# Making the second batch's first channel operands and its sums during the first batch

### What is the reference?

```python
def channel_stage(x, g_ln, w_ch1, w_ch2):
    mu = np.mean(x, axis=-1, keepdims=True)
    var = np.mean((x - mu) ** 2, axis=-1, keepdims=True)
    xn = (x - mu) / np.sqrt(var + 1e-06) * g_ln
    ch = np.maximum(xn @ w_ch1, 0.0) @ w_ch2
    return (x + ch).astype(np.float32)
```

### What was edited?

Buffers of their own hold operands 0 and 1 of batch 1 (`BHlate`, `BLlate`) and its last two sums (`Tlate`). GpSimd makes batch 1's first three sums after pairs 1, 2 and 3 of batch 0, and the fourth before pair 7. ScalarE and VectorE make operands 0 and 1 between pairs 6 and 7; the other five stay in pair 7.

```diff
         P1s, U2s, U3s, U4s, C11s, C21s, C22s, C12s = (put(n, [P, C], F32) for n in (
             "P1s", "U2s", "U3s", "U4s", "C11s", "C21s", "C22s", "C12s"))
+        Tlate = [put("Tlate0", [P, 2, C], F32)]
         assert cursor[0] <= end_a
+        EARLY = 2
+        cursor[0] = base_late
+        BHlate, BLlate = ([put(f"{n}late{i}", [P, 2, C], F32R) for i in range(EARLY)] for n in ("BH", "BL"))
+        Tlate.append(put("Tlate1", [P, 2, C], F32))
+        assert cursor[0] <= base_raw
         assert end_b <= nc.sbuf_usable_end, (end_b, nc.sbuf_usable_end)
 
 
...
+        def t_of(b, n):
+
+            return Tsum[n % 2] if b == 0 or n < 2 else Tlate[n - 2]
+
+        def operand_of(b, i):
+
+            return (BHlate[i], BLlate[i]) if b > 0 and i < EARLY else (BH[i], BL[i])
+
         def pt(n, j):
...
-            def t_sums_12(b):
+            def t_sum_1(b):
 
                 pool.wait_ge(xn_copied, 2 * KD * (b + 1))
                 if b > 0:
                     pool.wait_ge(b_lo, PRODUCTS * b)
-                nc.gpsimd.tensor_tensor(Tsum[0][:, :, :], block_of(0, 1), block_of(0, 0), ALU.subtract).then_inc(t_sum, 1)
+                nc.gpsimd.tensor_tensor(t_of(b, 0)[:, :, :], block_of(0, 1), block_of(0, 0), ALU.subtract).then_inc(t_sum, 1)
+
+            def t_sum_2(b):
+
                 pool.wait_ge(t_sum, 4 * b + 1)
-                nc.gpsimd.tensor_tensor(Tsum[1][:, :, :], block_of(1, 1), Tsum[0][:, :, :], ALU.subtract).then_inc(t_sum, 1)
-
-            def t_sums_34(b):
-
-                pool.wait_ge(b_lo, PRODUCTS * b + 4)
-                nc.gpsimd.tensor_tensor(Tsum[0][:, :, :], block_of(1, 1), block_of(0, 1), ALU.subtract).then_inc(t_sum, 1)
-                nc.gpsimd.tensor_tensor(Tsum[1][:, :, :], block_of(1, 0), Tsum[1][:, :, :], ALU.subtract).then_inc(t_sum, 1)
+                nc.gpsimd.tensor_tensor(t_of(b, 1)[:, :, :], block_of(1, 1), t_of(b, 0)[:, :, :], ALU.subtract).then_inc(t_sum, 1)
+
+            def t_sum_3(b):
+
+                if b == 0:
+                    pool.wait_ge(b_lo, 4)
+                nc.gpsimd.tensor_tensor(t_of(b, 2)[:, :, :], block_of(1, 1), block_of(0, 1), ALU.subtract).then_inc(t_sum, 1)
+
+            def t_sum_4(b):
+
+                pool.wait_ge(t_sum, 4 * b + 2)
+                nc.gpsimd.tensor_tensor(t_of(b, 3)[:, :, :], block_of(1, 0), t_of(b, 1)[:, :, :], ALU.subtract).then_inc(t_sum, 1)
 
...
             w2(0, 0, 16)
             w1_low(0, 0)
             w1_low(1, 1)
             channel_pair(1, 1, 16)
+            t_sum_1(1)
+            channel_pair(2, 0, 32)
+            t_sum_2(1)
+            channel_pair(3, 1, 32)
+            t_sum_3(1)
             for b in range(B):
                 g0, l0 = NPR * b, NPR // 2 * b
-                with pool.Fori(1 - b, NPR // 2 - 1) as j:
+                with pool.Fori(2 * (1 - b), NPR // 2 - 1) as j:
                     for s in range(2):
                         channel_pair(g0 + 2 * j + s, s, 16 * (l0 + j + 1))
                 channel_pair(g0 + NPR - 2, 0, 16 * (l0 + NPR // 2))
                 if b == 0:
-                    t_sums_12(1)
+                    t_sum_4(1)
                 channel_pair(g0 + NPR - 1, 1, 16 * (l0 + NPR // 2), more=b < B - 1)
-                if b == 0:
-                    t_sums_34(1)
...
-
+            def product(b, s, i, a):
+
+                high, low = operand_of(b, i)
                 for k in range(2):
                     cols = slice((2 * a + k) * P, (2 * a + k + 1) * P)
                     last = three(bank[:, H_BANK + (s + i) % 2, 0:C], W1H[s][:, cols], W1L[s][:, cols],
-                                 BH[i][:, k, :], BL[i][:, k, :], k == 0, k == 1)
+                                 high[:, k, :], low[:, k, :], k == 0, k == 1)
...
 
-                if b > 0:
+                if b > 0 and i >= EARLY:
                     act.wait_ge(p_mm, PRODUCTS * (NPR * b - 1) + i + 1)
                 if i in T_SUM:
                     act.wait_ge(t_sum, 4 * b + T_SUM[i] + 1)
-                    rounded(BH[i][:, :, :], Tsum[T_SUM[i] % 2][:, :, :], b_hi)
+                    rounded(operand_of(b, i)[0][:, :, :], t_of(b, T_SUM[i])[:, :, :], b_hi)
                 else:
-                    rounded(BH[i][:, :, :], block_of(*T_BLOCK[i]), b_hi)
+                    rounded(operand_of(b, i)[0][:, :, :], block_of(*T_BLOCK[i]), b_hi)
...
                 prepare(0)
-                if operands:
-                    operand_hi(b + 1, 0)
...
                         normalise(B - 1, t)
-                if operands:
-                    operand_hi(b + 1, 1)
...
                 channel_pair(b, g + NPR - 2, 0, 16 * (l + NPR // 2))
+                if b < B - 1:
+                    for i in range(EARLY):
+                        operand_hi(b + 1, i)
                 channel_pair(b, g + NPR - 1, 1, 16 * (l + NPR // 2 + 1), more=b < B - 1, operands=b < B - 1)
...
             def operand_low(b, i):
 
                 dve.wait_ge(b_hi, PRODUCTS * b + i + 1)
+                high, low = operand_of(b, i)
                 if i in T_SUM:
-                    src = Tsum[T_SUM[i] % 2][:, :, :]
+                    src = t_of(b, T_SUM[i])[:, :, :]
                 else:
                     src = block_of(*T_BLOCK[i])
-                nc.vector.tensor_tensor(BL[i][:, :, :], src, f32(BH[i][:, :, :]), ALU.subtract).then_inc(b_lo, 1)
+                nc.vector.tensor_tensor(low[:, :, :], src, f32(high[:, :, :]), ALU.subtract).then_inc(b_lo, 1)
...
                 if operands:
-                    for i in range(3):
+                    for i in range(EARLY, 3):
                         operand_low(b + 1, i)
...
                 channel_pair(b, g + NPR - 2, 0, 16 * (l + NPR // 2))
+                if b < B - 1:
+                    for i in range(EARLY):
+                        operand_low(b + 1, i)
                 channel_pair(b, g + NPR - 1, 1, 16 * (l + NPR // 2 + 1), more=b < B - 1, operands=b < B - 1)
```

More of the change, by code:

```diff
@@ L691, in _ @@
                 split_piece(n)
-            t_sums_12(0)
-            t_sums_34(0)
+            t_sum_1(0)
+            t_sum_2(0)
+            t_sum_3(0)
+            t_sum_4(0)
             pool.wait_ge(s_mm, 2 * KU * B)
@@ L910, in xn_transposes @@
                 last.then_inc(xn_tr, 1)
-            def product(s, i, a):
+            def product(b, s, i, a):
+                high, low = operand_of(b, i)
                 for k in range(2):
@@ L982, in channel_pair @@
                     pe.wait_ge(b_lo, PRODUCTS * b + 1)
-                product(s, 0, 0)
+                product(b, s, 0, 0)
                 meanwhile(0)
@@ L987, in channel_pair @@
                     pe.wait_ge(b_lo, PRODUCTS * b + 2)
-                product(s, 1, 1)
+                product(b, s, 1, 1)
                 meanwhile(1)
@@ L993, in channel_pair @@
                     pe.wait_ge(b_lo, PRODUCTS * b + 3)
-                product(s, 2, 4)
+                product(b, s, 2, 4)
                 meanwhile(2)
@@ L998, in channel_pair @@
                     pe.wait_ge(b_lo, PRODUCTS * b + 4)
-                product(s, 3, 3)
+                product(b, s, 3, 3)
                 meanwhile(3)
@@ L1004, in channel_pair @@
                     pe.wait_ge(b_lo, PRODUCTS * b + 5)
-                product(s, 4, 5)
+                product(b, s, 4, 5)
                 meanwhile(4)
@@ L1009, in channel_pair @@
                     pe.wait_ge(b_lo, PRODUCTS * b + 6)
-                product(s, 5, 2)
+                product(b, s, 5, 2)
                 meanwhile(5)
@@ L1014, in channel_pair @@
                     pe.wait_ge(b_lo, PRODUCTS * b + 7)
-                product(s, 6, 6)
+                product(b, s, 6, 6)
                 meanwhile(6)
```

### Where does the old version spend its time?

One profiled execution on the slowest core, in us unless ns is written; L12 is line 12 of the kernel. 1 busy time (PEld: TensorE's weight loads), 2 busy tenths in 40 slices (PEclk: granted clock), 3 DMA queues, 4 the chain that ended last, 5 costly groups with the idle time before them and its releaser, 6 DMA issues.

```text
span 644.6 us, 11798 instructions
## 1 busy us (share of the span) xinstructions
PE 630.3 (98%) x3564; PEld 566.6 (88%) x3564; DVE 455.6 (71%) x857; ACT 325.5 (50%) x712; POOL 370.9 (58%) x343
## 2 busy tenths in 40 slices
PE   6999999999999999999999999999999899999997
PEld 3899999999999989998899988889888688898886
DVE  5999999999999728347455896755557986555534
ACT  3888888988889725123442456322224323222210
POOL 7676889999988327300010645755577846566520
PEclk9999999999999999999999999999999999999999
DMA  6868767677654115200000110311121061111002
GB/s 186 272 195 217 188 170 224 184 184 195 166 156 117 44 47 193 83 0 1 2 0 1 66 66 7 125 66 65 65 66 66 17 213 66 67 65 65 1 1 98
DMA packets 29694, 64.59 MB, mean 100 GB/s; under 512 B 4504, under 2 KB 14232, under 8 KB 29656
## 3 DMA queue, kind: packets, MB, share of 16 engines
q1 hardware_dynamic: 28152, 58.62, 30.4%
q0 software_dynamic: 1344, 5.51, 2.8%
q10 hardware_dynamic: 160, 0.00, 0.0%
HBM read 48.62 MB, written 4.67 MB: 83 GB/s over the span
## 4 chain that ended last, share of the span: by engine, by line
PE 88%; DVE 7%; issue 2%; ACT 1%; DVEq 0%; ACTq 0%
PE bank L716 19%; PE bank L717 19%; PE bank L718 19%; PE bank L767 10%; PE bank L781 5%; PE bank L735 5%; PE bank L783 5%; PE bank L736 5%; DVE BL L1431 2%; PE bank L742 1%; DVE bn L1368 1%; DVE gate L1582 1%; PE bank L908 1%; DVE negated L1315 0%; DVE PTl L1330 0%
## 5 line engine op out<-in xcount | busy, mean ns | idle before, releaser
L1330 DVE SCALAR_TENSOR_TENSOR PTl<-bank,PTh 128x384 fp32r<-128x384 f32 x192 | 97.9, 551 | 6.3 <-ACT PTh L1061 5.3
L1315 DVE TENSOR_SCALAR_CACHE_REDUCE negated<-bank 128x768 bf16<-128x768 f32 x96 | 91.9, 958 | 14.6 <-PE bank L736 11.5
L1061 ACT ACTIVATE PTh<-bank 128x384 fp32r<-128x384 f32 x192 | 84.2, 493 | 17.3 <-PE bank L767 16.4
L1066 ACT ACTIVATE Pe<-bank,neg_max 128x768 f32<-128x768 f32 x96 | 87.2, 909 | 7.9 <-DVE negated L1315 7.7
L767 PE MATMUL bank<-cst,Pe 128*128 128x128 f32 x576 | 81.1, 276 | 0.9 <-DVE PTl L1330 0.9
L716 PE MATMUL bank<-BH,W1H 128*128 128x384 f32 x224 | 76.3, 341 | 3.8 <-DVE C11s L1462 2.2
L716 PE MATMUL bank<-W2H,Hh 128*128 128x512 f32 x192 | 76.2, 397 | 1.0 <-DVE Hl L1468 1.0
L767 PEld LDWEIGHTS bank<-cst,Pe 128*128 128x128 f32 x576 | 65.9, 140 | 12.3 <-DVE PTl L1330 3.7
L717 PE MATMUL bank<-W2L,Hh 128*128 128x512 f32 x192 | 76.3, 398 | 0.0
L718 PE MATMUL bank<-W2H,Hl 128*128 128x512 f32 x192 | 76.1, 396 | 0.0
L718 PE MATMUL bank<-BH,W1L 128*128 128x384 f32 x224 | 75.5, 337 | 0.0
(11 more groups left out here) (158 smaller groups left out, 1466.4 us busy)
## 6 DMA issues: line engine op xcount, KB each, us to landing
w_pair<-w_ch SPq DMA_DIRECT2D x16, 1024.0 KB, 4.9
q_raw<-qqT SPq DMA_DIRECT2D x16, 384.0 KB, 3.3
k_raw<-kkT SPq DMA_DIRECT2D x16, 384.0 KB, 3.8
v_raw<-v SPq DMA_DIRECT2D x16, 192.0 KB, 2.8
Xun<-OT SPq DMA_DIRECT2D x32, 96.0 KB, 2.8
Rden<-rden_rows SPq DMA_DIRECT2D x16, 192.0 KB, 3.7
out<-Y SPq DMA_DIRECT2D x12, 256.0 KB, 2.0
qk_raw<-qqT SPq DMA_DIRECT2D x15, 192.0 KB, 3.2
```

The costliest lines, as they stand in the source:

```text
L1066: nc.scalar.activation(Pe[n % 2][:, :].rearrange("p (c n) -> p c n", c=2), bank[:, 2 * (n % 2):2 * (n % 2) + 2, 0:C], ACT.Exp, bias=neg_ma ...
L1315: nc.vector.tensor_scalar(halves(negated[:, :]), bank[:, 2 * (n % 2):2 * (n % 2) + 2, 0:C], -SCALE, NO_MATCH, ALU.mult, ALU.min, accum_out ...
L1330: nc.vector.scalar_tensor_tensor(out=PTl[m][part], in0=pt(n, j).rearrange("p (k q) -> p k q", k=HC), scalar=EVERY_KEY, in1=f32(PTh[m][part ...
```

### How fast was the old version?

| | before |
|---|---|
| median of 3 runs | 646.09 us (646.07 to 647.19) |
| profiled execution | 646.45 us, its span 644.6 us |
| PE (TensorE matmul) busy | 630.3 us, 98% |
| DVE (VectorE) busy | 455.6 us, 71% |
| POOL (GpSimd) busy | 370.9 us, 58% |
| ACT (ScalarE) busy | 325.5 us, 50% |
| chain that ended last | PE 88%, DVE 7%, issue 2%, ACT 1% |

### What was expected?

The prediction took TensorE, busy for 98% of the span, to bound the kernel. Its terms, -0.2 + 0.5 - 1.1, came to -0.8 us, giving 645.3 us with a range of 643.2 to 646.9 us.

### Did it help?

About level: a run takes 0.27% more time than it did.

The kernel with the change took 648.57 us (median of 7 runs, 647.51 to 648.74); the kernel before took 646.19 us (7 runs, 645.99 to 647.19). The ratio is 1.0027, with a 95% interval of 1.0017 to 1.0037: slower, by about 0.3%.

The account below looks back on a forecast made before the run.

Parts of the forecast that it names:

- the gain at 0.2 us: Pair 7 of batch 0: without the first two BL, VectorE would wait for ScalarE's BH, so only 0.2 us gained.
- the term of 0.5 us: Before pair 7: the two moved BL, beside GpSimd's W2 split, may make U2s, S and U4s 0.5 us later.
- 1.0 to 1.3 us sooner: Pair 8: moved sums let GpSimd begin W2 about a microsecond sooner, 1.0 to 1.3 us for the late C11s.
- the lower clock remains with the wait for C11s: Last three BL stay put, so a long C11s wait and the lower clock remain; clock cost about 1.8 us.
- The rival that the forecast named: Moved BL delay U4s by more than 2 us, nothing comes back, time near 647.8 us; no separate chance given.
- The chance of 0.13 for slower: Whole kernel: chance 0.13 of slower by over 0.2%, against 0.40 faster by over 0.2% and 0.47 within 0.2%.

Follow-up runs that it names:

- the second (0.4 us, 1.0006): The unaltered change measured again beside the kernel before on the same chip: 647.46 us against 647.07 us, ratio 1.0006 (0.9992 to 1.0020).

### Why the forecast of a small gain was wrong

The main cause of the loss: the two subtractions BL that the change puts between pairs 6 and 7 of batch 0 (pair 7 is its last) run beside GpSimd's split of W2, take 3.19 us there, and delay VectorE's last weight sum S of pair 7 by 1.7 us, and through them the high part BH of operand 2, its BL and the addition U4s, on which TensorE waits 1.9 us instead of 0.9 us. With the operands moved but the sums left in place the kernel took 648.51 us, 1.0021 of the kernel before beside it; with the sums moved but the operands left in place it took 645.52 us, 0.9976 of it. All times of the change's trace below are lowered by 0.82 us, by which that trace lagged before pair 7.

- The forecast said that little of what the change removes from pair 7 is on the path, since the third BL must wait for ScalarE's BH, and put the gain at 0.2 us. The mechanism was right: with the two operands made after pair 1, VectorE waited 1.52 us for that BH, and U4s came only 0.7 us sooner than before, part of it because the third BL took 1.51 us instead of 2.05 us.
- The step that failed is the term of 0.5 us by which the moved BL were to make U2s, S and U4s late. S was 1.70 us late and U4s 1.02 us. The 0.5 us matches what one BL of 2 us leaves over an idle gap of 1.53 us; two went there, and nothing was put down for what lies behind them. VectorE's two idle gaps in that stretch were 1.53 and 1.29 us, 2.82 us in all. Into them (and past them) went 3.19 us of BL, and the operations behind them slid under GpSimd's splits and grew: the first S from 0.83 to 1.51 us, the second from 0.68 to 1.05, Hl from 0.55 to 0.92. That makes 3.19 + 0.68 + 0.37 + 0.37 = 4.61 us, 1.79 us more than the gaps hold, against the 1.70 us seen. With GpSimd's W2L of the same pair left out, the two BL took 2.09 us, the second S 0.41 us, and the kernel 645.51 us, 0.9980 of before.
- The forecast saw that S holds W1H and W1H holds BH, and used it only to discount the gain. The same chain carries a loss, too. With ScalarE's BH put ahead of that W1H, and everything else as in the change, U4s came 2.1 us sooner, and the kernel took 645.21 us, 0.9971 of before.
- The forecast had the moved sums let GpSimd begin the W2 of the next pair (pair 8) about a microsecond sooner, and C11s of that pair come 1.0 to 1.3 us sooner. That was nearly right alone: 0.84 us with only the sums moved. In the change nothing of it was left. There GpSimd, without the sums, begins that W2 when TensorE has finished with the old one, and TensorE was late, by the longer wait for U4s and by the spell at the lower clock behind it (about 1.7 us by its windows of 0.92, 0.50 and 0.73): 505.78 - 0.82 = 504.96 us against 503.28 us before. C11s came at 513.98 - 0.82 = 513.16 us against 511.79 us, 1.37 us late.
- The forecast that the lower clock remains with the wait for C11s was wrong. In three traces of the change it came behind the wait for U4s and not behind that for C11s. It may also have come more often: a granted clock below 1.00 in 18 of 20 runs of the change, and in 44 of 77 of the kernel before. Side by side on one chip it was 12 of 13 against 12 of 17, too few to settle it. A spell in the trace before averages 0.89 over 16 us, some 1.8 us of full-speed time.

The rival that the forecast named, the moved BL delaying U4s with nothing coming back, is what happened in kind, by 1.02 us and not by more than 2 us; the first measured time, 648.57 us, lies above the 647.8 us that it gave.

As an estimate, the time from C12s of pair 6 to the end is 0.5 to 0.7 us longer in the change's three traces (160.3 to 160.5 us) than in that of before (159.8 us), with one spell in each. If the spells are more frequent by 0.90 - 0.57 = 0.33, this adds 0.6 us at 1.8 us each. Together that is 1.1 to 1.3 us, between the first measurement (2.4 us by the medians, 1.7 us by the ratio 1.0027) and the second (0.4 us, 1.0006). Why these two differ stays open. In the first, the runs of the change fell into two groups, at 647.5 to 647.7 and at 648.6 to 648.7 us, and the trace is of the lower one; the clocks of the upper group run from 0.995 to 1.00, so they do not part the two.

The chance of 0.13 for slower was too small for a sum that rested on an engine with a queue in program order and 1.5 us of room.

### What carries over to other kernels?

When work is moved into an engine's idle gap, add up the gap, the work, and what the operations behind it grow by once they meet the neighbour engine; then follow the first late operation through the other engines until it meets the bottleneck engine. Where a chain of two engines (here S, W1H, BH, BL) passes through work that is not needed yet, try the order first: one ScalarE instruction made earlier, with the operands left in their bad place, brought 0.9971 of before, as good as making the operands much earlier (0.9975). Work that is due late, like the last three BL of the batch, should not stand as a block ahead of additions that are due now: spreading them over the next pair in the kernel before brought 0.9975.

### What did the hardware show beside that?

TensorE's waits of nearly the same length were followed by the lower clock unequally often. A wait of 1.9 us for U4s in pair 7 was followed by it in all five traces that had one; a wait of 1.7 to 2.0 us for C11s in pair 8 in 3 of 9. Three versions have neither of these waits in their traces: the kernel before with its last three BL spread over pair 8, the same with the early sums and ScalarE's BH made first, and that with the operands made after pair 1. They showed no clock below 1.00 in 23 runs; their longest waits were 0.9 to 1.0 us. All but the change have one trace each. What tells the two places apart was not tried.

At the very start, TensorE's first four matmuls on the hash planes took 1.46 us in the trace before and 2.73 us in that after, and the matmuls behind them began at 11.01 and at 11.97 us. From there comes the 0.82 us that the latter trails by when pair 7 begins. The granted clock is given as 1.00 there in both, so what made them longer is not shown. It has nothing to do with the change: a second trace of the same changed kernel had 1.46 us, a third 2.73.
